# Channel attention and two MLPs: q and k cut into seventeen chunks and squared by operand, q's inverse norms made on columns and spread over the rows by products with the identity

### Which function is being tuned?

```python
# q, k, v: (1, 6016, 256); both w_in: (256, 2048); both w_out: (2048, 256)
def _attn_ref(q, k, v, tau):
    qn = q / (np.linalg.norm(q, axis=1, keepdims=True) + 1e-06)
    kn = k / (np.linalg.norm(k, axis=1, keepdims=True) + 1e-06)
    s = kn.transpose(0, 2, 1) @ qn / tau
    s = s - s.max(-1, keepdims=True)
    a = np.exp(s)
    a /= a.sum(-1, keepdims=True) + 1e-09
    return (v @ a).astype(np.float32)

def _moe_ref(x, w_in, w_out):
    r = np.maximum(x @ w_in, 0.0)
    return ((r * r) @ w_out).astype(np.float32)

def _moe2_ref(x, w_in, w_out):
    h = x @ w_in
    return (np.maximum(0.01 * h, h) @ w_out).astype(np.float32)

# result: _moe2_ref(_moe_ref(_attn_ref(q, k, v, tau)))
```

### What does the change do?

The opening is cut into chunks of 1, 2, 2 and fourteen times 3 tiles. q and k of a chunk have semaphores of their own; ScalarE squares one operand of a chunk in one instruction, up to 128x768, into one of three places of two PSUM banks, and VectorE adds it to three partial sums for each operand, which are cleared first. TensorE sums both operands' partial sums into columns, in products with two columns of ones (three parts by two blocks, for each operand), q's at the start of the last chunk but one of the tail and k's one tile later. The roots, the added epsilon and the reciprocals are made on 128x2 columns for both; q's inverse norms are then spread into a row by products of a column repeated over 128 columns with the identity, one for each block, and ScalarE copies that row to SBUF. ScalarE's cast of the second weight chunk comes after this copy, and VectorE's low parts of the first two weight chunks come in halves, later than before.

```diff
@@ -16,20 +16,22 @@
 TOKEN_TILES = 12
 QK_SLOTS = 8
 QK_TILES = 3
-EDGES = 2
-MAIN_CHUNKS = (0, 1, 2, 4, 3, 5, 7, 6, 9, 11, 8, 10)
-TAIL_CHUNKS = (13, 14, 12)
-SPLIT_CHUNKS = (3, 6, 8, 10, 12)
+SIZES = (1, 2, 2) + (3,) * 14
+MAIN_CHUNKS = (0, 1, 2, 3, 4, 6, 5, 7, 9, 8, 11, 13, 10, 12)
+TAIL_CHUNKS = (15, 16, 14)
+SPLIT_CHUNKS = (5, 8, 10, 12, 14)
 SPLIT_PLACES = (2, 0, 1, 3, 2)
-CAST_BY_ACT = 8
-EARLY_CHUNKS = 2
-EDGES_AFTER = 2
-SQ_BANKS = 6
+CAST_BY_ACT = 10
+EARLY_CHUNKS = 3
+SQ_PLACES = 3
 WARM_UP = 6
+Q_SUMS_AT = 0
+K_SUMS_AT = 1
+Q_ROW_AT = 1
 CHUNK = 1024
 SBUF_BASE = 16512
...
@@ -191,10 +192,12 @@
         acc = [[banks[4 + 2 * j + o] for j in range(2)] for o in range(CB)]
         gram = [banks[i][:, 0:C] for i in (6, 7)]
-        sq = [banks[i].rearrange("p (i c) -> p i c", i=2) for i in range(SQ_BANKS)]
-        k_sums = banks[2][:, 0:2 * CB].rearrange("p (b two) -> p b two", two=2)
-        q_sums = banks[3][:, 0:C]
+        def sq_place(n):
+            i = 2 * (n % SQ_PLACES)
+            return psum[:, i:i + 2, :].rearrange("p a c -> p (a c)")
+        sums = [banks[i][:, 0:2 * CB].rearrange("p (b two) -> p b two", two=2) for i in (2, 3)]
+        q_row = banks[0][:, 0:C]
         eT_banks = [banks[i][:, 0:CB * P] for i in (4, 5)]
...
@@ -295,6 +300,19 @@
         USED_ORDER = MAIN_CHUNKS + TAIL_CHUNKS
         assert sorted(USED_ORDER) == list(range(QK_CHUNKS)) and TAIL_CHUNKS[-1] in SPLIT_CHUNKS
+        def slot_of(c):
+            return (c - 1) % QK_SLOTS if c > 0 else QK_SLOTS
+        def tiles_of(c):
+            return qk[:, slot_of(c), :, 0:SIZES[c], :] if c > 0 else first_tile[:, :, :, :]
+        def chunk_tokens(c):
+            return bass.ds(sum(SIZES[0:c]), SIZES[c])
+        def wait_loaded(engine, c, i):
+            engine.wait_ge((q_loaded, k_loaded)[i][slot_of(c)], 16 * (max(c - 1, 0) // QK_SLOTS + 1))
         def wait_used(engine, c):
             if c != USED_ORDER[-1]:
                 engine.wait_ge(chunk_used, USED_ORDER.index(c) + 1)
...
@@ -351,26 +371,15 @@
         @block.sync
         def _(sp):
-            def chunk_tokens(c):
-                return bass.ds(EDGES + c * QK_TILES, QK_TILES)
-            def load_chunk(c):
-                if c >= QK_SLOTS:
+            for c in range(EARLY_CHUNKS):
+                sp.dma_start(tiles_of(c)[:, 0, :, :], q_t[:, chunk_tokens(c), :]).then_inc(q_loaded[slot_of(c)], 16)
+            for c in range(EARLY_CHUNKS, QK_CHUNKS):
+                if c > QK_SLOTS:
                     wait_taken(sp, c - QK_SLOTS)
-                    sp.wait_ge(squared, square_of(c - QK_SLOTS, QK_TILES - 1) + 1)
+                    sp.wait_ge(squared, square_of(c - QK_SLOTS, 1) + 1)
                 for i, src in enumerate((q_t, k_t)):
-                    sp.dma_start(qk[:, c % QK_SLOTS, i, :, :], src[:, chunk_tokens(c), :]
-                                 ).then_inc(qk_loaded[c % QK_SLOTS], 16)
-            sp.dma_start(edge[:, 0, 0, :], q_t[:, 0, :]).then_inc(edge_loaded[0], 16)
-            for c in range(EARLY_CHUNKS):
-                sp.dma_start(qk[:, c, 0, :, :], q_t[:, chunk_tokens(c), :]).then_inc(qk_loaded[c], 16)
-            for c in range(EARLY_CHUNKS, QK_CHUNKS):
-                load_chunk(c)
-                if c == EDGES_AFTER:
-                    for i, src in enumerate((q_t, k_t)):
-                        sp.dma_start(edge[:, 1, i, :], src[:, 1, :]).then_inc(edge_loaded[1], 16)
+                    sp.dma_start(tiles_of(c)[:, i, :, :], src[:, chunk_tokens(c), :]
+                                 ).then_inc((q_loaded, k_loaded)[i][slot_of(c)], 16)
             def load_raw0():
...
@@ -556,41 +564,48 @@
             def wait_chunk(c):
                 if c not in SPLIT_CHUNKS:
-                    pe.wait_ge(qk_loaded[c % QK_SLOTS], 32 * (c // QK_SLOTS + 1))
+                    wait_loaded(pe, c, 0)
+                    wait_loaded(pe, c, 1)
             fill = nc.const_aps.tensor(1.0, [P, P], F32)
             for i in range(WARM_UP):
                 pe.matmul(gram[0][:, 0:P], fill, fill, start=True, stop=True)
-            def gram_edge(t):
-                pe.wait_ge(edge_loaded[t], 32)
-                for b in range(CB):
-                    gram_half(b, edge[:, t, 0, :], edge[:, t, 1, :], t == 0, False)
-            gram_edge(0)
             for c in MAIN_CHUNKS:
                 wait_chunk(c)
-                for t in range(QK_TILES):
+                for t in range(SIZES[c]):
                     for b in range(CB):
                         last = gram_chunk(b, c, t)
                 last.then_inc(chunk_used, 1)
-                if c == EDGES_AFTER:
-                    gram_edge(1)
+            def column_sums(i):
+                pe.wait_ge(constants, 1)
+                pe.wait_ge(squares_added, square_of(QK_CHUNKS - 1, i) + 1)
+                for b in range(CB):
+                    for part in range(QK_TILES):
+                        last = pe.matmul(sums[i][:, b, :], sq_sum[:, i, part, b * P:(b + 1) * P], ones[:, 0:2],
+                                         start=part == 0, stop=part == QK_TILES - 1)
+                last.then_inc(sums_ready[i], 1)
+            def spread_q():
+                pe.wait_ge(constants, 2)
+                pe.wait_ge(inverted, 1)
+                for b in range(CB):
+                    last = pe.matmul(q_row[:, b * P:(b + 1) * P], inv[:, 0, b:b + 1].broadcast_to([P, P]), ident[:, :],
+                                     start=True, stop=True)
+                last.then_inc(q_row_ready, 1)
             for c in TAIL_CHUNKS:
                 wait_chunk(c)
                 for t in range(QK_TILES):
-                    if c == TAIL_CHUNKS[-2] and t == QK_TILES - 1:
-                        pe.wait_ge(constants, 1)
-                        pe.wait_ge(chunk_added, TILES - 1)
-                        pe.matmul(q_sums, ones[:, :], sq_sum[:, 0, 0, :], start=True, stop=True).then_inc(q_sums_ready, 1)
-                        for b in range(CB):
-                            total = pe.matmul(k_sums[:, b, :], sq_sum[:, 0, 1, b * P:(b + 1) * P], ones[:, 0:2],
-                                              start=True, stop=True)
-                        total.then_inc(k_sums_ready, 1)
+                    if c == TAIL_CHUNKS[-2] and t == Q_SUMS_AT:
+                        column_sums(0)
+                    if c == TAIL_CHUNKS[-2] and t == K_SUMS_AT:
+                        column_sums(1)
+                    if c == TAIL_CHUNKS[-1] and t == Q_ROW_AT:
+                        spread_q()
                     last = gram_chunk(0, c, t)
             last.then_inc(gram_ready, 1)
             def transposes(i):
...
@@ -737,37 +752,26 @@
         @block.scalar
         def _(act):
-            act.dma_start(edge[:, 0, 1, :], k_t[:, 0, :]).then_inc(edge_loaded[0], 16)
             for c in range(EARLY_CHUNKS):
-                act.dma_start(qk[:, c, 1, :, :], k_t[:, bass.ds(EDGES + c * QK_TILES, QK_TILES), :]
-                              ).then_inc(qk_loaded[c], 16)
+                act.dma_start(tiles_of(c)[:, 1, :, :], k_t[:, chunk_tokens(c), :]).then_inc(k_loaded[slot_of(c)], 16)
             act.wait_ge(constants, 1)
             act.activation(warm[:, 0:1], ones[:, 0:1], ACT.Sqrt)
-            def square_tile(m, held):
-                if m < 2:
-                    place = sq_sum[:, m, :, :]
-                else:
-                    place = sq[m % SQ_BANKS]
-                    if m >= 2 + SQ_BANKS:
-                        act.wait_ge(chunk_added, m - 1 - SQ_BANKS)
-                act.activation(place, held, ACT.Square).then_inc(squared, 1)
             for c in range(QK_CHUNKS):
-                slot = c % QK_SLOTS
-                act.wait_ge(qk_loaded[slot], 32 * (c // QK_SLOTS + 1))
                 if c == CAST_BY_ACT:
                     high = qk_hi[SPLIT_CHUNKS.index(c)]
+                    wait_loaded(act, c, 0)
+                    wait_loaded(act, c, 1)
                     for t in range(QK_TILES):
-                        act.activation(high[:, :, t, :], qk[:, slot, :, t, :], ACT.Copy).then_inc(act_hi, 1)
-                for t in range(QK_TILES):
-                    square_tile(square_of(c, t), qk[:, slot, :, t, :])
-                if c == EDGES_AFTER:
-                    for t in range(EDGES):
-                        act.wait_ge(edge_loaded[t], 32)
-                        square_tile(square_of(c, QK_TILES + t), edge[:, t, :, :])
+                        act.activation(high[:, :, t, :], tiles_of(c)[:, :, t, :], ACT.Copy).then_inc(act_hi, 1)
+                for i in range(2):
+                    m = square_of(c, i)
+                    wait_loaded(act, c, i)
+                    if m >= SQ_PLACES:
+                        act.wait_ge(squares_added, m - SQ_PLACES + 1)
+                    act.activation(squares_of(c, i), tiles_of(c)[:, i, :, :], ACT.Square).then_inc(squared, 1)
             def weights_hi(n):
                 held, hi, _ = wi1_chunk(n)
```

(120 more changed lines are left out.)

3 lines of the change are left out of this document (removed).

### What did one profiled run look like?

The page is one execution under the profiler, slowest core; times in us unless marked ns, Lnnn a source line. Parts: engine busy times, 40 slices in busy tenths (PEclk is TensorE's granted clock), DMA queues, the critical chain, the costliest instruction groups (busy, mean ns, idle before and its releaser), DMA issues.

```text
span 1019.7 us, 13197 instructions
## 1 busy us (share of the span) xinstructions
PE 1014.8 (100%) x4608; PEld 858.5 (84%) x4608; DVE 724.4 (71%) x1195; ACT 675.8 (66%) x1189; POOL 31.4 (3%) x38
## 2 busy tenths in 40 slices
PE   9999999999999999999999999999999999999998
PEld 8888888888888888888888888888888888888887
DVE  6999766667667666666558677867777777777665
ACT  7898877777777777777666556555555556555454
POOL 5700000000000000000000000000000000000000
PEclk9999999999999999999999999999999999999999
DMA  9800121140130131125361001002002002000001
GB/s 364 315 21 22 33 81 48 51 137 32 67 137 31 68 121 49 68 77 190 114 210 63 1 25 58 1 1 80 1 1 81 1 1 82 1 1 35 6 0 42
DMA packets 33874, 69.27 MB, mean 68 GB/s; under 512 B 2832, under 2 KB 18704, under 8 KB 33808
## 3 DMA queue, kind: packets, MB, share of 16 engines
q1 hardware_dynamic: 33232, 67.25, 18.9%
q10 hardware_dynamic: 576, 1.18, 0.3%
HBM read 44.56 MB, written 23.86 MB: 67 GB/s over the span
## 4 chain that ended last, share of the span: by engine, by line
PE 99%; DMA 0%; ACT 0%; ACTq 0%; issue 0%
PE psum L537 32%; PE psum L539 32%; PE psum L538 32%; PE psum L544 3%; DMA qk<-in_k 0%; PE psum L589 0%; ACT out_buf L1022 0%; PE psum L600 0%; ACTq L740 0%; PE psum L591 0%
## 5 line engine op out<-in xcount | busy, mean ns | idle before, releaser
L885 ACT ACTIVATE g_hi<-g 128x496 fp32r<-128x496 f32 (+1 forms) x384 | 237.7, 619 | 200.1 <-DVE g L1196 76.3
L1186 DVE TENSOR_TENSOR g_lo<-g,g_hi 128x496 fp32r<-128x496 f32 (+1 forms) x384 | 260.2, 678 | 137.7 <-ACT g_hi L885 135.4
L537 PE MATMUL psum<-g_hi,wout_hi 128*128 128x496 f32 (+1 forms) x768 | 295.4, 385 | 0.0
L539 PE MATMUL psum<-g_hi,wout_lo 128*128 128x496 f32 (+1 forms) x768 | 295.4, 385 | 0.0
L538 PE MATMUL psum<-g_lo,wout_hi 128*128 128x496 f32 (+1 forms) x768 | 295.4, 385 | 0.0
L539 PE MATMUL psum<-xop_hi,win_lo 128*128 128x496 f32 (+1 forms) x672 | 258.5, 385 | 0.0
L537 PE MATMUL psum<-xop_hi,win_hi 128*128 128x496 f32 (+1 forms) x672 | 258.4, 385 | 0.0
L538 PE MATMUL psum<-xop_lo,win_hi 128*128 128x496 f32 (+1 forms) x672 | 258.4, 385 | 0.0
L537 PEld LDWEIGHTS psum<-g_hi,wout_hi 128*128 128x128 f32 x768 | 144.2, 188 | 26.6
L538 PEld LDWEIGHTS psum<-g_lo,wout_hi 128*128 128x128 f32 x768 | 144.2, 188 | 26.5
L539 PEld LDWEIGHTS psum<-g_hi,wout_lo 128*128 128x128 f32 x768 | 144.2, 188 | 26.5
(11 more groups left out here) (105 smaller groups left out, 694.4 us busy)
## 6 DMA issues: line engine op xcount, KB each, us to landing
up_parts<-park_up SPq DMA_DIRECT2D x8, 896.0 KB, 4.3
qk<-in_q SPq DMA_DIRECT2D x15, 384.0 KB, 9.4
qk<-in_k SPq DMA_DIRECT2D x13, 384.0 KB, 10.8
stage_o<-in_w_out SPq DMA_DIRECT2D x16, 256.0 KB, 3.4
down_parts<-park_down SPq DMA_DIRECT2D x8, 512.0 KB, 2.9
raw<-in_vT SPq DMA_DIRECT2D x8, 496.0 KB, 4.8
x_tiles<-out_buf SPq DMA_DIRECT2D x8, 496.0 KB, 2.9
raw<-x_tiles SPq DMA_DIRECT2D x8, 496.0 KB, 4.2
```

The source lines that it names most:

```text
L537: pe.matmul(out, a_hi, b_hi, start=start and i == 0, stop=False, **more)
L539: last = pe.matmul(out, a_lo, b_hi, start=False, stop=stop and i == len(operands) - 1, **more)
L885: act.activation(g_hi[:, tile, 0:W], g[:, tile, 0:W], ACT.Copy).then_inc(g_hi_made[tile], 1)
L1186: dve.tensor_tensor(g_lo[:, tile, 0:W], g[:, tile, 0:W], g_hi[:, tile, 0:W].bitcast(F32), ALU.subtract).then_inc(g_split[tile], 1)
```

### What were the times without the change?

| | |
|---|---|
| median of 3 runs | 1021.64 us (1021.59 to 1022.3) |
| span of the profiled execution | 1019.7 us |
| TensorE (PE) busy | 1014.8 us, 100% |
| VectorE (DVE) busy | 724.4 us, 71% |
| ScalarE (ACT) busy | 675.8 us, 66% |
| GpSimd (POOL) busy | 31.4 us, 3% |
| moved in the first two of 40 slices | 364 and 315 GB/s |
| granted TensorE clock | 0.9 or more of full speed in all slices |

### What was predicted before the run?

TensorE was taken to bound the opening: +2.6 us products, -0.7 us chunks, +0.3 us exponential wait gave +2.2 us, less a few tenths for closer packing: about 1023.5 us, range 1021.4 to 1025.0 us.

### Did it help?

Slower: a run takes 0.53% more time than it did.

The changed kernel takes 1027.25 us (median of 5 runs, 1026.06 to 1028.59) against 1021.62 us: 5.6 us longer, a ratio of 1.0053 (95% interval 1.0042 to 1.0065). I had forecast 1023.5 us, with 1025.0 us as the upper bound. The profiled execution took 1027.64 us, with a span of 1026.0 us (1019.7 before).

A forecast was written before the change was run, and what follows sets the result against it.

The forecast's parts named there:

- the chunk term: Opening loads: a third of a 768 KB chunk at 364 GB/s, 0.7 us off the longest load wait of 1.3 us.
- Net +2.6 us: TensorE before the first gram half ends: 3.3 us new sums, 0.5 us identity products, less about 1.2 us removed.
- The wait for the first exponential: Before the first transposes: ScalarE's row copy delays the second weight cast, leaving about half a microsecond instead of 0.2 us.
- The shorter norm chain: VectorE's long 128x256 reciprocal goes; scores can begin when the first gram half ends, instead of some 0.8 us after.

The follow-up runs named there:

- both edits together: Kernel with weight order, 128 columns of ones and three-tile chunks put right, plus q's row made as before and k's parts added by VectorE: 1023.3 us.

### Why was the prediction wrong?

I had forecast 1023.5 us, +1.9 us, with most of it from more products on TensorE, and measured +5.6 us. The direction, and the view that TensorE's list bounds the opening so that every added instruction moves the end, were right. In the profiled executions, which lie 6.1 us apart at the first product of the MLPs, the kernel lost 2.0 us to added products on TensorE, 1.5 us to a lower TensorE clock behind them, 1.3 us to later loads at the start and 1.2 us to a late exponential. So only a third of the loss is TensorE's added work, and that third was forecast, even a little too high; the main cause of the miss is the other 4 us. The steps that failed are the chunk term, forecast as a gain of 0.7 us and measured as a loss of 1.3 us, the clock, which had no term, and the wait for the second exponential, which had none either.

- **"Net +2.6 us" of products: right in kind, somewhat too high.** I priced a two-column instruction at 0.14 us; it measured 0.105 us. At full clock the sums and the spread added 2.0 us (from the first split chunk to the second gram half 23.92 us before; 25.96 us in an execution at full clock with the same sums, in which only two counts that GpSimd waits for were changed). With chunks of 1, 3, 3, 3, 1 and twelve times 3 tiles, 128 columns of ones and the weight work in its old order, so with little but the products left of the change, the kernel took 1023.64 us, 2.2 us above the runs of before beside it. Making q's row as before gave 0.45 us of it back, and letting VectorE add k's three parts 0.8 us.
- **The clock: the term that was missing.** Behind the 24 instructions of two columns the granted clock fell from 2.4 to 1.2 GHz for about 3.5 us, which stretched that part by another 1.5 us: 27.50 us, against 25.96 us with the same sums at full clock. With 128 columns of ones instead of two, and nothing else changed, the clock stayed at full speed and the 1.5 us came back in the trace (median 1026.21 us). Twenty more such instructions in the kernel before cost 2.1 us, and in four runs of six 1.3 to 1.9 us more at clock 0.998. The Trainium skill, in "TensorE: Matmul & The Clock Gate", "Part 1: The HAM clock gate", says that the gate passes half the pulses when the array has been idle. The traces agree on the level, 0.50; but PE's row reads 1.00 busy in each microsecond before the fall, with the 24 instructions of two columns among its work, so the busy share of the profile gave no warning. The drop is not certain: it was in four of five runs of the changed kernel and in one of five when the order of the weight work was put back.
- **"Given back: smaller first chunks, 0.7 us": the wrong sign, and the largest single error, 2.0 us.** The kernel lost 1.3 us there. I took the rate of the first slice of the page (364 GB/s) for the smaller loads too. With two tiles to a partition the queues moved 240 to 397 GB/s between 4 and 8 us instead of 369 to 418 GB/s. Two kernels that differed in the chunks alone took 1023.64 us with three-tile chunks and 1024.75 us with the small ones, so the chunks account for 1.1 us; in three of seven profiled executions with three-tile chunks the start was late too, in one by load waits and in two with TensorE at half pace.
- **The wait for the first exponential: right, but hidden; that for the second: missed.** I expected ScalarE's copy of the row, with the weight cast behind it, to leave a wait of half a microsecond before the first transposes instead of 0.2 us. In the profiled execution of the change that stretch grew by only 0.02 us, because the lower clock made TensorE late as well. At full clock, with only GpSimd's counts changed, the wait was 0.5 us and the stretch 0.2 us longer; with the order of the weight work put back it was gone. What also came late, and was not forecast, was the second exponential, by 1.2 us: GpSimd waits for a count of low weight parts that was raised from two to three, and the third is now made behind the first numerators; ScalarE waits for GpSimd with that exponential two places behind in its list. Lowering the count alone mended this wait but gave 0.7 us back at the next, a fold product that needed a low part VectorE made late. With the whole order of weight casts and low parts as before, both stretches returned (4.21 and 5.71 us, 4.28 and 5.71 us before). I had read the diff's counts and not followed where the third one is made.
- **The shorter norm chain: right, and worth nothing.** VectorE's reciprocal of 1.75 us went, and the scores started 0.2 us after the second gram half instead of 0.9 us. But TensorE has that half to work on meanwhile, and waited only 0.2 us for this chain before.

The range, up to 1025.0 us, was too narrow for a sum of terms that were each read from another form of instruction or load than the one that the change brings. Put right in order, clock and chunks, the new form takes 1023.64 us. That this lies next to the forecast of 1023.5 us is partly luck: the forecast held products 0.6 us too dear and a gain from the chunks of 0.7 us that did not come.

What is not settled: why the loads run slower at the start with the smaller chunks, why TensorE is late in some executions with either chunks, why the clock falls in some executions and not in others, and how much of the difference between the medians belongs to the clock.

### What carries over to other kernels?

Look at the granted clock behind a train of tiny products before you price it: here twenty of them cost 2.1 us of their own, and 1.3 to 1.9 us more in the executions with the lower clock, while 128 columns of ones cost almost the same as two. When the order of a chain is changed, follow each count that another engine waits for to the instruction that now makes it; a shorter chain that was hidden gains nothing, while a moved one can hold an engine two steps away. And do not cut the first loads of a stream below the size whose rate was measured.

### What did the runs show of the hardware?

The clock after small products falls in some executions only. Counting runs with a mean clock of 0.998 or less: 13 of 26 runs of the five kernels with 24 two-column instructions, 3 of 61 of the eight kernels of this case with wide ones (8 to 24 instructions for the sums), none of the 49 of the kernel before beside them, which has four such instructions.

An addition of VectorE, 128x256 with both inputs in SBUF, took 2.60 us beside GpSimd's work and 0.42 us without it. The Trainium skill, in "SBUF — State Buffer", "SBUF: two separate sides", says that such an operation and one of GpSimd that reads SBUF shut each other out for a whole instruction. The trace agrees with it: the long addition ended 0.3 us after GpSimd's last operation. An addition of 128x768 with one input in PSUM took 0.95 us beside GpSimd's work and 0.95 us without it.

At the start TensorE can be at half pace with a clock column that reads 1.00. With k's parts added by VectorE, TensorE made about half as many instructions in the window from 6 to 10 us (12) as in the kernel with q's row as before (22). The windows view of PE for the first of them (window, length, PE busy, granted clock, DMA share, GB/s):

```profile
6.00:8.00 2.00, 1.95 (x5) 1.00 1.04 416
8.00:10.00 2.00, 2.00 (x7) 1.00 1.05 394
```

And for the second:

```profile
6.00:8.00 2.00, 2.00 (x10) 1.00 1.02 410
8.00:10.00 2.00, 2.00 (x12) 1.00 1.06 392
```

The runs of the first kernel fell into two groups, seven at 1022.54 to 1023.25 us and four at 1024.48 to 1024.83 us, and the profiled one belongs to the second, with its first split chunk at 18.93 instead of 16.93 us. The 28 runs of the kernel before beside it stayed within 1021.33 to 1022.51 us. With both edits together the profiled execution was as slow from 6 to 10 us (11 instructions). Why the kernels of the new form have this late start more often was not found.
